# Order of SyncE's key and output transfers, and of warm-up work, in a fused attention, MLP and soft-experts kernel

### What does this kernel compute?

```python
for t in range(S):                      # attention, r k v w: (4, 8, 768, 48)
    cur = u * k_t (x) v_t
    y[t] = r_t @ (state + cur)
    state = w_t * state + k_t (x) v_t
h = x @ w_in                            # (3072, 384) @ (384, 2048)
x = (h * (1 / (1 + exp(-1.702 * h)))) @ w_out
logits = x @ phi                        # (3072, 32)
slot_input = softmax(logits, 0).T @ x
slot_out[e] = maximum(slot_input[e] @ w1[e], 0) @ w2[e]
out = softmax(logits, 1) @ slot_out
```

### What was edited?

SyncE's `spread_keys` becomes two functions, and for chunks that are not the first of a step the output store and the load of `vn` stand between them. Some parts of chunks 3, 4 and 5 move by one slot or more.

```diff
-LONG_WARM = (512,) * 5
+LONG_WARM = (512,) * 3 + (256,) * 6
...
-        place_parts(2, scan=1, invert=2, grow=2, weigh=3, decayed=3, turn=4, mask=7, across=6)
-        place_parts(3, load_n=5, scan=5, invert=6, grow=6, decayed=7, turn=8, weigh=9, across=9)
-        place_parts(4, load_w=7, load_k=9, load_r=10, load_n=11, scan=13, invert=14, grow=14, weigh=16, decayed=15, turn=16, across=19)
-        place_parts(5, load_w=15, load_k=16, load_r=17, load_n=18, scan=17, invert=18, grow=18, weigh=21, decayed=19, turn=20, across=23)
+        place_parts(2, scan=1, invert=2, grow=2, decayed=3, turn=4, mask=7, across=6)
+        place_parts(3, load_n=2, scan=5, invert=6, grow=6, decayed=7, turn=8, weigh=9, across=9)
+        place_parts(4, load_w=7, load_k=9, load_r=10, load_n=11, scan=12, invert=13, grow=13, weigh=16, decayed=15, turn=16, across=19)
+        place_parts(5, load_w=15, load_k=16, load_r=17, load_n=18, scan=17, invert=19, grow=19, weigh=21, decayed=20, turn=21, across=23)
...
-            def spread_keys(n):
+            def keys_out(n):
...
+            def keys_back(n):
+
                 sp.wait_ge(blocks_out, 16 * FB * (n - FLIP + 1))
                 sp.wait_ge(meetings, met_in[n - 2])
...
+            sp.dma_start(u_row[:, :], urow).then_inc(u_row_in, 16)
+            sp.dma_start(natural[:, :, :], rknat[PRE]).then_inc(rows_in, 16)
             load_stage(1)
             load_stage(2)
             for n in range(NCH):
...
-                if n == 0:
-                    sp.dma_start(u_row[:, :], urow).then_inc(u_row_in, 16)
-                if n == 1:
-                    sp.dma_start(natural[:, :, :], rknat[PRE]).then_inc(rows_in, 16)
-                if n + 1 in firsts:
-                    spread_keys(n + 1)
-                if FLIP <= n + 2 < NCH and n + 2 not in firsts:
-                    spread_keys(n + 2)
+                step_ends = n + 1 in firsts
+                keys_ahead = FLIP <= n + 2 < NCH and n + 2 not in firsts
+                if step_ends:
+                    keys_out(n + 1)
+                    keys_back(n + 1)
+                if keys_ahead:
+                    keys_out(n + 2)
+                    if step_ends:
+                        keys_back(n + 2)
                 sp.wait_ge(y_done, n + 1)
                 if n >= PRE:
                     store_y(n)
                 if n + 2 < NCH and n != FULL - 1:
                     load_vn(n + 2)
+                if keys_ahead and not step_ends:
+                    keys_back(n + 2)
...
                 high_first(0)
+                distances(3)
                 high_first(1)
-                distances(3)
                 excesses(3)
...
                 rest_x(dve, 0, 1)
+                weigh(PRE)
                 dve.wait_ge(flag_psum, 1)
...
                 sum_bounds(0)
-                keep_warm(WARM)
                 sum_bounds(1)
```

### What did one profiled run look like?

One profiled execution on the slowest core, in us unless ns is written; L12 is line 12 of the kernel. 1 busy time (PEld: TensorE's weight loads), 2 busy tenths in 40 slices (PEclk: granted clock), 3 DMA queues, 4 the chain that ended last, 5 costly groups with the idle time before them and its releaser, 6 DMA issues.

```text
span 573.1 us, 15137 instructions
## 1 busy us (share of the span) xinstructions
PE 550.6 (96%) x6214; PEld 502.6 (88%) x6214; DVE 327.3 (57%) x648; ACT 294.3 (51%) x636; POOL 10.3 (2%) x28
## 2 busy tenths in 40 slices
PE   8979999999999999999999999999999999999983
PEld 6879889999989999998999989998999999998332
DVE  8879787768855664675457555655652224323304
ACT  2776746656654455444644464437344546553313
POOL 5010000000000000000000000000000000000000
PEclk9899999999999999999999999999999999999997
DMA  8985633434545453445434542454231496667718
GB/s 305 364 216 180 194 92 108 117 93 122 149 107 127 108 143 67 114 113 145 94 77 126 141 119 69 121 127 111 73 80 30 162 385 226 229 208 252 265 67 329
DMA packets 91367, 88.16 MB, mean 154 GB/s; under 512 B 34768, under 2 KB 71248, under 8 KB 91296
## 3 DMA queue, kind: packets, MB, share of 16 engines
q1 hardware_dynamic: 79792, 61.89, 35.9%
q10 hardware_dynamic: 10704, 22.13, 13.9%
q0 software_dynamic: 800, 3.15, 1.6%
HBM read 74.43 MB, written 12.71 MB: 152 GB/s over the span
## 4 chain that ended last, share of the span: by engine, by line
PE 67%; DMA 13%; DVE 7%; ACT 5%; SPq 4%; issue 3%; ACTq 0%; DVEq 0%
PE hps L1492 27%; PE acc L1624 26%; DMA x<-y_scratch 3%; DMA y_scratch<-ybuf 3%; DMA key_blocks<-turned 2%; SPq L683 2%; DMA w2s<-w 2%; DVE inv L1078 2%; DMA raw<-dmaj 1%; PE mps L1728 1%; PE zps L1395 1%; SPq L677 1%; PE mps L1695 1%; PE mps L1708 1%; DMA out<-obuf 1%
## 5 line engine op out<-in xcount | busy, mean ns | idle before, releaser
L1252 DVE TENSOR_TENSOR gl<-g,gh 128x384 fp32r<-128x384 f32 (+1 forms) x144 | 73.4, 510 | 170.9 <-ACT gh L935 170.2
L1492 PE MATMUL hps<-xh,wi_hi 128*128 128x384 f32 (+1 forms) x432 | 145.1, 336 | 3.4 <-issue 2.3
L1492 PE MATMUL hps<-xh,wi_lo 128*128 128x384 f32 (+1 forms) x432 | 137.3, 318 | 0.0
L1492 PE MATMUL hps<-xl,wi_hi 128*128 128x384 f32 (+1 forms) x432 | 137.0, 317 | 0.0
L1624 PE MATMUL acc<-wo_hi,gl 128*128 128x384 f32 x384 | 129.7, 338 | 0.0
L1624 PE MATMUL acc<-wo_lo,gh 128*128 128x384 f32 x384 | 129.5, 337 | 0.0
L1624 PE MATMUL acc<-wo_hi,gh 128*128 128x384 f32 x384 | 129.2, 336 | 0.0
L935 ACT ACTIVATE gh<-g 128x384 fp32r<-128x384 f32 (+1 forms) x144 | 70.5, 490 | 100.7 <-PE acc L1624 99.8
L924 ACT ACTIVATE g<-hps 128x384 f32<-128x384 f32 (+1 forms) x144 | 65.5, 455 | 73.9 <-PE hps L1492 72.7
L1492 PEld LDWEIGHTS hps<-xh,wi_hi 128*128 128x128 f32 x432 | 81.2, 188 | 11.9 <-issue 7.8
L1492 PEld LDWEIGHTS hps<-xl,wi_hi 128*128 128x128 f32 x432 | 81.4, 188 | 0.0
(11 more groups left out here) (257 smaller groups left out, 784.6 us busy)
## 6 DMA issues: line engine op xcount, KB each, us to landing
w1s<-w SPq DMA_DIRECT2D x16, 768.0 KB, 6.4
w2s<-w SPq DMA_DIRECT2D x16, 768.0 KB, 6.3
natural<-rknat ACTq DMA_DIRECT2D x21, 384.0 KB, 3.1
vn<-vnat SPq DMA_DIRECT2D x24, 192.0 KB, 3.2
tests<-wall SPq DMA_DIRECT2D x6, 768.0 KB, 13.3
out<-obuf SPq DMA_DIRECT2D x12, 384.0 KB, 3.9
raw<-dmaj ACTq DMA_DIRECT2D x20, 226.2 KB, 2.7
raw<-dmaj ACTq DMA_DIRECT2D x20, 225.8 KB, 3.1
```

What stands on the lines that cost most here:

```text
L1252: dve.tensor_tensor(out=gl[F % 2][:, 0:wide], in0=g32[F % 2][:, 0:wide], in1=gh[F % 2][:, 0:wide].bitcast(fp32), op=ALU.subtract).then_inc ...
L1492: last = pe.matmul(hps[F % 2][:, 0:wide], w[:, g, at:at + 128], v[i % 2][:, g, 0:wide], start=m == 0, stop=m == 3 * G - 1)
```

### How long did it take before?

| | before |
|---|---|
| median of 3 runs | 573.99 us (573.0 to 581.85) |
| the profiled execution: its own time, its span | 574.88 us, 573.1 us |
| TensorE matmul, busy | 550.6 us (96%) |
| TensorE weight load, busy | 502.6 us (88%) |
| VectorE, busy | 327.3 us (57%) |
| ScalarE, busy | 294.3 us (51%) |
| mean granted TensorE clock | 0.991 |
| chain that ended last | PE 67%, DMA 13%, DVE 7%, ACT 5%, SPq 4%, issue 3% |

### What was expected?

The prediction took TensorE to bound the kernel, with gains only in the prologue and few waits. Terms of -1.2 and -1.9 made about 3 us off 573.99, so 571.0 us, between 568.5 and 574.0.

### What happened to the run time?

New time over old: 0.9921, so faster.

| | before | changed |
|---|---|---|
| median, 20 executions each | 576.03 us (571.63 to 581.85) | 571.8 us (569.39 to 573.63, and one of 2374.4) |
| ratio | | 0.9921 (95% interval 0.9898 to 0.9944) |
| the profiled execution, its span | 574.88 us, 573.1 us | 572.89 us, 571.2 us |
| TensorE matmul, weight load, busy | 550.6, 502.6 us | 550.7, 505.0 us |
| granted clock, mean | 0.991 | 0.987 |

The kernel is faster by 0.8%: by the ratio 4.5 us of 576, by the medians 4.2 us. The one execution of 2374.4 us stands outside the ratio, and no trace of it exists. The profiled pair is only 1.9 us apart, less than half of the measured gain, so this one pair of traces can't explain it alone.

What follows compares the result with a forecast made beforehand.

Steps and rivals of the forecast that it cites:

- TensorE bounds the kernel: Whole kernel: TensorE busy for all but 1.3 us from 250 to 350 us, named waits some 12 us; other arithmetic hidden.
- The store between the two key transfers lets x land earlier: Steady stretch: store overlaps the 3.43 us landing wait, x lands about 3 us earlier; gain at most 1.9 us on TensorE.
- More warm-up columns hold the clock between 15 and 30 us: Prologue: 0.7 us there, about as much in the outputs behind, less some 0.2 us of added columns; counted as -1.2.
- Two loads moved ahead delay the weight stages by 1.5 us: Prologue: loads ahead of the weight stages delay these by about 1.5 us, mostly covered by the wait for the flag.
- The earlier test piece of ScalarE and VectorE's `weigh` before the flag cancel: Prologue: ScalarE's tests end up to 0.8 us earlier, about 1.5 us of VectorE work precedes the flag; counted zero.
- The other side, 579 us by keys that come late to their meeting: Slower case: late kb, eight chunks at 0.5 us, plus 1.5 us in the prologue; slower by over 2%: 0.01.

### Why the prediction held its number and missed part of its reasons

**The main cause.** The kernel gained 4.5 us of 576 from two of its edits: SyncE's new order (the output is stored before the turned keys are read back) and the new warm-up products on TensorE. With the new order alone the steady stretch of a traced execution became 3.04 us shorter. With the new warm-up beside it the median was 571.4 us, against 573.73 us without it, because a group of executions some 5 us longer, in which TensorE stalls behind a branch near 32 us, is gone. The two together gave a ratio of 0.9928 (0.9898 to 0.9958), the whole change 0.9921 (0.9898 to 0.9944). The share of the order rests on traces: its median alone, 0.9988 (0.9949 to 1.0026), is not clear of noise.

**TensorE bounds the kernel, so only its few waits and the prologue can give anything: right.** TensorE is busy for 550.6 us before and 550.7 us after, and the time went where it had been idle. Two readings were off and change nothing: of the 100 us from 250 to 350 us it is idle for 1.0 us and not 1.3, and its named waits come to 13.1 us and not some 12.

**The store between the two key transfers lets x land earlier: the mechanism is right, the term was mis-sized, and the saving was put down to the wrong part.** The prediction counted at most 1.9 us, the two named waits of TensorE on `grown`. The starts of ScalarE's gelu, piece by piece of the hidden layer, show 3.04 us between pieces 72 and 112 (253 to 406 us), at three places; the named waits held only a part of the time by which TensorE fell behind. VectorE's idle time before `xl` fell from 10.3 to 0.2 us between 150 and 520 us. The prediction put the saving down to the overlap of the store with the wait for the keys' landing (3.43 us). With that wait put back ahead of the store, the kernel took 571.5 us and kept the whole 3.04 us: to take the four read-back issues, 2.56 us of SyncE's queue, from ahead of the store was enough. How much the old order costs depends on the execution: with it put back into the changed kernel, the traced execution was 1.67 us longer between the same pieces than with the new one, not 3.04, and the median was 573.1 against 571.8 us. Between these pieces nine traced executions with the new order agree within 0.2 us, and the two with the old order take 3.04 and 1.67 us more, so "at most 1.9 us" was too little for one of the two.

**More warm-up columns hold the clock between 15 and 30 us, worth 1.2 us: the reason failed, and the warm-up is worth something for another one.** The clock there is 1.00 in the profiled execution of the changed kernel and was 0.89 before. But eleven traces don't bear out that the warm-up does it: with the old warm-up one of six is below 1.00 (that 0.89), with the new one also one of five (0.77, in the kernel with the wait for the landing put back). And in the profiled execution of the changed kernel TensorE then stood 4.29 us and ran at 1.2 GHz up to about 40 us, and ScalarE's gelu of its fourth hidden piece came 1.37 us later than before, not earlier. The warm-up pays in another way. With the new order alone 6 of 12 executions took 575.73 us or more and the others at most 571.73; the kernel before spreads over 571.6 to 581.9 us without so clear a gap. Three traces of that upper group show TensorE idle for 6.7 to 7.4 us behind its read of the flag and the branch, 5.9 to 7.0 us of it with all its data there. The granted clock was full when it went idle, fell in the midst of the idle stretch and was 1.2 GHz when it came back. Two more traces with the old warm-up stand there for 1.4 and 1.8 us with their data there, and one of these is the profiled execution of the kernel before; a sixth doesn't, and none of the five traces with the new warm-up does. None of 11 executions with the new warm-up and the new order took more than 573.82 us. With the old warm-up in the changed kernel the median rose to 573.25 us, with the short form of the stall in its trace, but no execution took more than 575.07 us, so whether the rest of the prologue bears on the size of the stall is open. One more thing stays open: the new warm-up has both more columns and nine more products on TensorE in all, and no run separates a busier TensorE from other places of its instructions in the blocks in which code is fetched.

The Trainium skill, in "Runtime: NRT & Kernel Launch", section "Instruction fetch mechanics", says that code is refilled in blocks of 16 KiB by the sequencer's own DMA queue and that a taken branch out of the window forces a fetch before execution goes on. The traces agree as far as they go: in the five executions that stand, a transfer of 16 KB on an instruction queue starts 2.8 to 3.3 us before TensorE goes on (at 32.8 to 36.5 us), and in the six that don't it starts at 28.2 to 30.9 us, while TensorE is still busy. Why the block comes late in some executions no run here shows.

**Two loads moved ahead delay the weight stages by 1.5 us, and the wait for the flag covers most of it: failed.** The second w_in piece was split at 32.86 us instead of 32.32, ScalarE idle 2.01 us ahead of it and TensorE 4.29 us. The loads' share of that is 0.5 us: with them put back the split came at 32.35 us and TensorE stood 3.0 us. It had no measurable price in the median, 571.53 us with the loads put back against 571.8.

**The earlier test piece of ScalarE and VectorE's `weigh` before the flag cancel, zero: right in sum.** The new order and the new warm-up without them took 571.4 us.

**The other side, 579 us by keys that come late to their meeting, did not come.** TensorE has no wait on `kb` from 150 to 520 us in the changed kernel. The turned keys are those of chunks 10 to 23 (56 issues, four for each chunk), nine of them not the first of a step; the text ahead of the prediction spoke of chunk 12, and the prediction counted eight. Eight at 0.5 us and 1.5 us on 573.99 us would also be 579.5 us.

So the sum of 3 us lay near the 4.5 us partly by luck: one term was too small, 1.9 for 1.7 to 3.0, and another stood for a loss of a different kind, a stall that is large only in some executions. The 571.0 us lay nearer to the measured 571.8 than the gain did, since the 573.99 us from which it was counted, a median of 3, is 2.0 us below the 576.03 us of 20 executions.

### What carries over to other kernels?

When the medians of many executions and one pair of traces differ by more than the trace can hold (4.5 against 1.9 us here), look at the list of times before the trace: two groups mean that something happens only sometimes, and it takes a trace from each group to see it. A wait that a view puts down to an engine can hide it: compare the end of that engine's work with the start of the next (1.4 us apart where the view said "gelu"). On a queue in program order, put the transfer on which a later engine's work hangs ahead of a batch of issues that nobody needs yet: moving four issues of 0.64 us was enough here, with the wait for the landing left in place. A ledger of one instruction's starts, piece by piece, found 3.04 us here where the named waits summed to 1.9.

### What was not expected of the hardware?

- Behind a flag read and a branch TensorE stood 2.0 us, until ScalarE's gelu came, in one execution, and 7.4 us, with the gelu long done, in another of the same program, with 16 KB instruction transfers at 29 and 36 us. The DMA engines were at a share of 1.08 from 30 to 35 us in both, so their load in that stretch doesn't tell the two apart.
- An idle stretch of 4.3 us left TensorE at 1.2 GHz behind it (clock 0.50 from 35 to 40 us in the changed kernel); one of 3.04 us, with the loads put back, did not (1.00 from 30 to 45 us), but one of 3.08 us, with SyncE's old order put back, did (0.50 from 35 to 40 us). The length of the stretch alone doesn't settle it.
